# Loads of keys and queries moved ahead of the store of the inverse, and w2 loaded and split one row a tile

## The chip, the cores and the metric

The kernel runs on one core of one Trainium2 chip. The metric is the device time of one execution in microseconds (us); the median of three runs of the kernel before is 261.28 us (261.14 to 261.87). Five engines work side by side: TensorE (PE in the profile), VectorE (DVE), ScalarE (ACT), GpSimd (POOL) and SyncE (SP). SP computes nothing here: it issues nearly all transfers, in program order, and a wait in front of one of its instructions holds back all that follow.

## The reference

Three layers, all in float32 and at float32 accuracy, for two batches of 768 positions:

```python
# 1. attention, 8 heads of 64, each query sees 8 global keys and the last 96
scores = q @ k.T / sqrt(64) - slope[h] * dist          # masked outside
a = exp(scores - max); a = a / (sum(a) + 1e-9)
x = a @ v                                              # heads joined: 512 channels
# 2. gated layer, causal convolution over 5 positions
gate = sigmoid(conv5(x, conv_w)); x = (gate * (x @ w_val)) @ w_out
# 3. gated layer of width 1024, centred convolution over 3 positions
h = relu(x @ w_in); gate = sigmoid(conv3(h, conv_w)); out = (h * gate) @ w_out
```

The second layer's w_out and the third's w_in have nothing between them but a product, so the kernel multiplies them first (W). The third layer's w_out is called w2 here. A float32 product is made of three products with operands split into a high and a low part (w2h and w2l for w2, xh and xl for x, wvh and wvl for w_val).

## The kernel before, in words

**Stages.** PE first makes W (0 to about 34 us). Then comes attention over 12 tiles of 128 queries, t = 0 to 11 (tiles 0 to 5 are batch 0). Then come the layers, in three chunks of 512 positions, until the end.

**One tile of attention.** PE multiplies queries and keys (`qk`, L525), DVE subtracts the bias and finds the extreme (`score`, L982), ACT takes the exponential (`exp_of`, L732), PE turns the probabilities (`turn`, L544 to L547), ACT and DVE copy them out of PSUM (`copy_t0` L739, `copy_t1` L989), PE multiplies by the values (`pv`, L559 and L563), and DVE takes the result to xT (`take_x`, L1005). The rows are not normalised until then. DVE makes the inverse of the row sums (`inverse`), turns it with a 32x32 transpose into one of two buffers (`turn_inverse`, L1001), and SP stores it to memory outside the core (`send_inverse`, L327) and reads it back spread over the partitions (`spread_inverse`, L335, two transfers). POOL multiplies xT by it (`scale_x`, L415).

**What orders these.** The order on every engine is written out by hand, and the engines meet in semaphores:

```python
def turn_inverse(t):            # DVE
    dve.wait_ge(reciprocal_done, t + 1)
    if t >= 2:
        dve.wait_ge(inv_sent[t % 2], 16 * (t // 2))
...
def spread_inverse(t):          # SP
    sp.wait_ge(inv_sent[slot], 16 * (t // 2 + 1))
    if t >= 2:
        sp.wait_ge(x_ready, t - 1)
```

So DVE may not turn the inverse of tile t before the store of tile t - 2 has landed, and SP may not spread that of tile t before its store has landed and POOL has scaled tile t - 2. Keys, queries and values lie in rings of four tiles. `load_q(t + 4)` waits for `qk(t)`, `load_k(t + 4)` for the first half of `qk(t + 1)`, and `load_v(t + 3)` for `pv(t - 1)`.

**POOL.** It copies the last 96 and the global keys of a tile into the window of the next (`key_window(t)`, L404, L408, L409), which `qk(t)` waits for. Between these it splits w2 (`split_w2(k)`, L421 and L423, one row of 128x512 each), splits the first chunk of x (`split_x`, L429 and L431, at t = 6 to 9) and scales x. It does all this in program order, and `split_w2(k)` waits for the transfer of row k of w2. `split_x(0)` waits for all of w2 to be split, as w2 lies under xh and xl.

Of the kernel before, what the change touches and what calls it, by code (L numbers as in the profile page):

```python
# [10 lines left out]
TILES = B * TPB  # L11
CT, FT = C // P, F // P
# [15 lines left out]
RING = 4  # L28
# [11 lines left out]
TAPS_FROM = N // P + 1  # L40
EARLY_STEPS = {t: 1 for t in range(TAPS_FROM + 3, TILES - 1)}
LATE_INVERSES = TILES - 2
SQUARE = 32


def program(nc, A_q, A_k, A_v, A_n, A_wval, A_w1t, A_win, A_w2, A_cw1, A_cw2, A_out):
# [7 lines left out]
    with ctx:  # L54
        def sb(name, shape, dt=f32, where=ctx):
            return where.enter_context(nc.sbuf_tensor(name, shape, dt))
# [70 lines left out]
        total_eps = sb("total_eps", [P, H], where=am)  # L127
        inv = sb("inv", [P, SQUARE], where=am)
        inv_rows = sb("inv_rows", [P, 2, SQUARE], where=am)

# [4 lines left out]
        attention_memory.close()  # L135
        inv_turned = nc.dram_tensor("inv_turned", (TILES, SQUARE, P), f32, kind="Internal").ap()

# [115 lines left out]
        def invT_of(t):  # L253
            return kW[:, 0, 2 * (t % 2):2 * (t % 2) + 2, :].rearrange("p a (b k) -> p (a b) k", b=2) if t >= LATE_INVERSES else invT[:, t % 2, :, :]

        def first_of_batch(t):
            return t % TPB == 0
# [35 lines left out]
        @block.sync  # L293
        def _(sp):
            sp.dma_start(win[:, 0, 0:F // 4], A_win[:, 0, 0:F // 4]).then_inc(start_in[0], 16)
            sp.dma_start(w1t[:, 0, P:C], A_w1t[:, 0, P:C]).then_inc(start_in[1], 16)
            for m in range(1, CT):
                sp.dma_start(w1t[:, m, :], A_w1t[:, m, :]).then_inc(w1_in[m], 16)
            sp.wait_ge(w1_in[2], 32)
            sp.dma_start(wval, A_wval).then_inc(wv_in, 16)  # L300
            sp.dma_start(win[:, :, F // 2:F], A_win[:, :, F // 2:F]).then_inc(win_in, 16)


            def load_q(t):
                if t >= RING:
                    sp.wait_ge(qk_done, 2 * (t - RING) + 2)
                sp.dma_start(q_rows[:, t % RING, :, :], A_q[:, t, :, :]).then_inc(q_in[t % RING], 16)

            def load_k(t):
                if t >= RING:  # L310
                    sp.wait_ge(qk_done, 2 * (t - RING) + 3)
                sp.dma_start(kW[:, t % RING, :, PREV:BAND], A_k[:, t, :, :]).then_inc(k_in[t % RING], 16)

            def load_v(t):
                if t >= RING:
                    sp.wait_ge(pv_done, t - RING + 1)
                slot = t % RING
                sp.dma_start(v_new[0:P - GLOB, slot, :], A_v[GLOB:P, t, :]).then_inc(v_in[slot], 16)
                sp.dma_start(v_new[P - GLOB:P, slot, :], A_v[0:GLOB, t // TPB * TPB, :]).then_inc(v_in[slot], 16)
                if not first_of_batch(t):  # L320
                    sp.dma_start(v_old[0:PREV, slot, :], A_v[P - PREV:P, t - 1, :]).then_inc(v_in[slot], 16)
                    sp.dma_start(v_old[PREV:OLD, slot, :], A_v[0:GLOB, t, :]).then_inc(v_in[slot], 16)

            def send_inverse(t):
                slot = t % 2
                sp.wait_ge(inverse_done, t + 1)
                sp.dma_start(inv_turned[t].rearrange("h (b q) -> b h q", q=SQUARE), inv_rows[:, slot, :]).then_inc(inv_sent[slot], 16)  # L327

            def spread_inverse(t):
                slot = t % 2  # L330
# [3 lines that stand above are left out]
                for e in range(2):  # L334
                    sp.dma_start(invT_of(t)[e * D:(e + 1) * D, :, :], inv_turned[t, e:H:2, :].partition_broadcast(D)).then_inc(invT_in[slot], 16)  # L335

            def load_w2(k):
                sp.dma_start(w2[:, k, :], A_w2[:, k, :]).then_inc(w2_in[k], 16)

            def general_load(m, first=False):  # L340
                tile = g_batch(m) * TPB
                pair = g_pair(m)
                if not first:
                    sp.wait_ge(g_pv, 2 * m)
                    sp.sem_inc(loading, 1)
                for e in range(2):
                    rows = slice(e * D, (e + 1) * D)
                    sp.dma_start(gq[:, e, :], A_q[rows, ds(tile + g_tile(m), 1), ds(pair, 1), :].rearrange("p t h s -> p (t h s)")).then_inc(g_in, 16)
                    sp.dma_start(gk[:, e, :, :], A_k[rows, ds(tile, TPB), ds(pair, 1), :].rearrange("p t h s -> p t (h s)")).then_inc(g_in, 16)
                sp.dma_start(gv[:, :, :], A_v[:, ds(tile, TPB), ds(2 * D * pair, 2 * D)]).then_inc(g_in, 16)  # L350

            with sp.If(banded(sp)):
                for t in range(RING):
                    load_q(t)
                    load_k(t)
                    load_v(t)
                for k in range(FT):
                    load_w2(k)
                for t in range(TILES):
                    send_inverse(t)  # L360
                    if t >= 1 and t - 1 + RING < TILES:
                        load_v(t - 1 + RING)
                    if t + RING < TILES:
                        load_q(t + RING)
                        load_k(t + RING)
                    spread_inverse(t)
            with sp.Else():
                sp.wait_ge(wvl_done, CT)
                general_load(0, first=True)
                for k in range(FT):  # L370
                    load_w2(k)
                with sp.Fori(1, G_STEPS) as m:
                    general_load(m)

            def store(c, ms):
                sp.wait_ge(o_free, CT * c + ms.stop)
                sp.dma_start(A_out[:, c, ms, :], ost(c)[:, ms, :]).then_inc(out_sent[c], 16)

            for c in range(CHUNKS - 1):
                store(c, slice(0, 2))  # L380
                store(c, slice(2, 4))
            store(CHUNKS - 1, slice(0, 2))
            store(CHUNKS - 1, slice(2, 3))
            store(CHUNKS - 1, slice(3, 4))
            for c in range(CHUNKS):
                sp.wait_ge(out_sent[c], 32 if c < CHUNKS - 1 else 48)
# [3 lines left out]
        def _(pool):  # L390
# [26 lines left out]
            def split_w2(k):  # L417
                pool.wait_ge(w2_in[k], 16)
                if k == 0:
                    pool.wait_ge(w_mm, 2 * CT)  # L420
                pool.tensor_copy(w2h[:, k, :], w2[:, k, :]).then_inc(w2h_done, 1)  # L421
                pool.wait_ge(w2h_done, k + 1)
                pool.tensor_tensor(w2l[:, k, :], w2[:, k, :], w2h[:, k, :].bitcast(f32), ALU.subtract).then_inc(w2l_done, 1)  # L423
# [9 lines left out]
            with pool.If(banded(pool)):  # L433
                pool.iota(rel[:, 0:KEYS], pattern=[[-1, KEYS]], base=PREV, channel_multiplier=1,
                          allow_small_or_imprecise_dtypes=True).then_inc(iotas, 1)
                pool.iota(rel[:, KEYS:KEYS + GLOB], pattern=[[-1, GLOB]], base=0, channel_multiplier=1,
                          allow_small_or_imprecise_dtypes=True).then_inc(iotas, 1)
                pool.iota(key, pattern=[[1, GLOB]], base=0, channel_multiplier=0,
                          allow_small_or_imprecise_dtypes=True).then_inc(iotas, 1)
                pool.wait_ge(consts, 2)  # L440
                pool.wait_ge(iotas, 3)
                pool.wait_ge(x_edges, 1)

                for t in range(3):
                    key_window(t)
                for t in range(TILES):
                    if t + 3 < TILES:
                        key_window(t + 3)
                    if t < FT // 2:
                        split_w2(2 * t)  # L450
                        split_w2(2 * t + 1)
                    if X_SPLIT_FROM <= t < X_SPLIT_FROM + CT:
                        split_x(t - X_SPLIT_FROM)
                    if t >= 1:
                        scale_x(t - 1)
                scale_x(TILES - 1)
# [250 lines left out]
        def _(act):  # L707
# [119 lines left out]

            act.wait_ge(x_ready, LATE_INVERSES)

# [435 lines left out]
```

## Time and profile before

| what | before |
|---|---|
| median of 3 runs | 261.28 us |
| profiled execution: time, span | 260.86 us, 259.1 us |
| PE busy | 248.1 us (96%) |
| DVE busy | 183.4 us (71%) |
| ACT busy | 147.8 us (57%) |
| POOL busy | 46.8 us (18%) |
| the chain that ended last, by engine | PE 84%, ACT 9%, DVE 5%, issue 2% |
| granted clock of TensorE | 1.00 over the whole span |

The span runs from the first to the last instruction; the time of that execution is 1.76 us more. Busy shares are means over stages that differ: the rows below are of the stage that the change touches.

### The profile page before, as it was taken

What the parts mean: (1) busy time and instruction counts of PE and PEld (TensorE: products, weight loads), DVE (VectorE), ACT (ScalarE), POOL (GpSimd) and SP (SyncE); (2) the same over time, 40 slices, a digit from 0 to 9 for tenths busy, and PEclk for the clock granted to TensorE, in tenths of its full rate; (3) what the DMA queues carried; (4) which work ended last, traced back from release to release, by engine and by line L of the source; (5) the groups of instructions that cost most, each with busy time, mean ns of one, the idle gap of its engine ahead of it and who ended that gap; (6) DMA issues with size and microseconds to landing.
All of it is one profiled execution on the core that took longest, in us unless ns stands there. A gap on an engine that the chain in (4) does not pass through costs nothing.

```text
span 259.1 us, 4771 instructions
## 1 busy us (share of the span) xinstructions
PE 248.1 (96%) x1702; PEld 199.7 (77%) x1702; DVE 183.4 (71%) x469; ACT 147.8 (57%) x346; POOL 46.8 (18%) x71
## 2 busy tenths in 40 slices
PE   8999989989789899999999999999999999999995
PEld 7644558888688778888888888888888888888883
DVE  0388369998989988989805969986139989990000
ACT  1061649999999854455517058855458559662100
POOL 1002255777478612000000000000000000000000
PEclk9999999999999999999999999999999999999999
DMA  6799957897976120000000000000000004004021
GB/s 204 266 341 270 287 199 202 248 239 229 271 220 202 57 74 4 0 4 0 0 0 3 0 0 0 1 3 0 0 0 3 0 0 162 3 0 162 0 115 47
DMA packets 24636, 24.69 MB, mean 95 GB/s; under 512 B 3732, under 2 KB 16532, under 8 KB 24484
## 3 DMA queue, kind: packets, MB, share of 16 engines
q1 hardware_dynamic: 23460, 23.37, 29.8%
q10 hardware_dynamic: 1152, 1.01, 1.2%
q8 instruction: 14, 0.23, 0.4%
q14 instruction: 10, 0.08, 0.1%
HBM read 21.03 MB, written 3.34 MB: 94 GB/s over the span
## 4 chain that ended last, share of the span: by engine, by line
PE 84%; ACT 9%; DVE 5%; issue 2%
PE ps L592 21%; PE ps L594 21%; PE ps L593 21%; PE ps L478 9%; ACT prob L732 6%; PE ps L559 3%; DVE prob L982 3%; PE ps L525 2%; PE ps L563 2%; ACT probT L739 2%; PE ps L493 2%; PE ps L489 1%; DVE probT L989 1%; DVE xT L1005 1%; ACT Wh L720 0%
## 5 line engine op out<-in xcount | busy, mean ns | idle before, releaser
L732 ACT ACTIVATE prob<-prob,low 128x232 f32<-128x232 f32 (+1 forms) x96 | 44.2, 465 | 4.9 <-DVE low L982 4.8
L1010 DVE SCALAR_TENSOR_TENSOR g<-xT,cw,g 128x512 f32<-128x512 f32 x48 | 34.7, 787 | 1.6 <-ACT g L767 1.6
L838 ACT ACTIVATE h<-ps 128x512 f32<-128x512 f32 x24 | 14.0, 596 | 31.2 <-PE ps L594 31.1
L982 DVE CUSTOM_DVE_ANT_0 prob<-ps,bias 128x232 f32<-128x232 f32 x80 | 28.0, 388 | 1.5 <-PE ps L525 1.5
L559 PE MATMUL ps<-probT,v_new 128*64 128x128 f32 x192 | 19.3, 280 | 6.5 <-ACT probT L739 6.5
L592 PE MATMUL ps<-gh,Wh 128*128 128x512 f32 x64 | 24.9, 389 | 0.0
L593 PE MATMUL ps<-gl,Wh 128*128 128x512 f32 x64 | 24.9, 389 | 0.0
L594 PE MATMUL ps<-gh,Wl 128*128 128x512 f32 x64 | 24.9, 389 | 0.0
L592 PE MATMUL ps<-hghA,w2h 128*128 128x512 f32 x64 | 24.9, 389 | 0.0
L593 PE MATMUL ps<-hglA,w2h 128*128 128x512 f32 x64 | 24.9, 389 | 0.0
L594 PE MATMUL ps<-hghA,w2l 128*128 128x512 f32 x64 | 24.9, 389 | 0.0
L478 PE MATMUL ps<-win,w1t 128*128 128x512 f32 x56 | 24.5, 594 | 0.0
L1172 DVE SCALAR_TENSOR_TENSOR hgA<-h,cw,hgA 128x512 f32<-128x512 f32 x32 | 21.8, 745 | 3.6 <-ACT hgA L850 3.6
L525 PE MATMUL ps<-kW,q_rows 64*128 64x232 f32 (+1 forms) x192 | 20.7, 355 | 0.0
L478 PEld LDWEIGHTS ps<-win,w1t 128*128 128x128 f32 x56 | 10.6, 190 | 12.6 <-issue 12.4
L592 PE MATMUL ps<-xh,wvh 128*128 128x512 f32 x48 | 19.0, 396 | 0.2 <-issue 0.2
L525 PEld LDWEIGHTS ps<-kW,q_rows 64*128 64x128 f32 x192 | 16.6, 186 | 3.0 <-issue 1.9
L594 PE MATMUL ps<-xh,wvl 128*128 128x512 f32 x48 | 18.7, 390 | 0.0
L593 PE MATMUL ps<-xl,wvh 128*128 128x512 f32 x48 | 18.7, 389 | 0.0
L732 ACT ACTIVATION_READ_ACCUMULATOR prob<-prob,low 128x1 f32 x96 | 18.4, 192 | 0.0
L559 PEld LDWEIGHTS ps<-probT,v_new 128*64 128x64 f32 x192 | 11.5, 135 | 8.8 <-issue 8.5
L861 ACT ACTIVATE xT<-ps 128x512 f32<-128x512 f32 x12 | 6.9, 595 | 19.6 <-PE ps L594 19.3
(110 smaller groups left out, 590.1 us busy)
## 6 DMA issues: line engine op xcount, KB each, us to landing
q_rows<-in_q SPq DMA_DIRECT2D x12, 256.0 KB, 4.3
kW<-in_k SPq DMA_DIRECT2D x12, 256.0 KB, 5.4
v_new<-in_v SPq DMA_DIRECT2D x12, 240.0 KB
invT<-inv_turned SPq DMA_DIRECT2D x20, 128.0 KB, 3.4
out<-xT SPq DMA_DIRECT2D x5, 512.0 KB, 2.8
w<-in_w SPq DMA_DIRECT2D x8, 256.0 KB, 9.3
v_old<-in_v SPq DMA_DIRECT2D x10, 192.0 KB
prob<-in_wval SPq DMA_DIRECT2D x1, 1024.0 KB, 4.9
```

The source lines that it names most:

```text
L478: return pe.matmul(WB(i), w1t[:, m, k * P:(k + 1) * P], win[:, m, half * 512:(half + 1) * 512], start=(m == 0), stop=(m == CT - 1))
L525: last = pe.matmul(SC(f, i % 2)[:, i // 2, OLD if first_of_batch(t) else 0:KEYS], q_rows[rows, slot, pair, :], keys, start=True, stop=True)
L559: last = pe.matmul(PO(t)[rows, j, :], v_new[:, slot, cols], new_keys_of(2 * j + e), start=True, stop=first_of_batch(t))
L592: pe.matmul(out, w_hi, x_hi, start=first, stop=False)
L593: pe.matmul(out, w_hi, x_lo, start=False, stop=False)
L594: return pe.matmul(out, w_lo, x_hi, start=False, stop=final)
L732: act.activation(part, part, ACT.Exp, scale=-1.0, bias=low[:, t % 2, i:i + 1], accum_out=total[:, t % 2, i, 0:1]).then_inc(exp_done, 1)
L838: act.activation(h_cols(m, c), pieces(HB(m), c), ACT.Relu).then_inc(relu_done, 1)
L861: act.activation(ost(c)[:, m, :], OB(c, m), ACT.Copy).then_inc(o_free, 1)
L982: dve.tensor_tensor_reduce(prob[:, t % 2, i, cols], SC(f, e)[:, i % HH // 2, cols], table, -SCALE, 3.0e38, ALU.add, ALU.min, low[:, t % 2, ...
L1010: dve.scalar_tensor_tensor(out=pieces(g[:, m, :], c), in0=x_cols(m, c, tap - PAD1), scalar=cw1[:, m, tap:tap + 1], in1=pieces(g[:, m, :], ...
L1172: dve.scalar_tensor_tensor(out=raw, in0=h_cols(m, c, tap - 1), scalar=cw2[:, m, tap:tap + 1], in1=raw, op0=ALU.mult, op1=ALU.add).then_inc ...
```

## The change

Three edits. On SP, `load_q` and `load_k` of tile t + 4 are issued in front of `send_inverse(t)` instead of behind it and the values. Three rows of w2 are loaded before the loop instead of eight, and the other five one a tile behind `spread_inverse(t)`, for t = 0 to 4. On POOL, rows of w2 are split two at t = 0, one each at t = 1 to 4 and two at t = 5, instead of two each at t = 0 to 3.

```diff
+W2_FIRST = 3
+W2_ROWS = {0: (0, 1), 1: (2,), 2: (3,), 3: (4,), 4: (5,), 5: (6, 7)}
...
-                for k in range(FT):
+                for k in range(W2_FIRST):
                     load_w2(k)
                 for t in range(TILES):
+                    if t + RING < TILES:
+                        load_q(t + RING)
+                        load_k(t + RING)
                     send_inverse(t)
                     if t >= 1 and t - 1 + RING < TILES:
                         load_v(t - 1 + RING)
-                    if t + RING < TILES:
-                        load_q(t + RING)
-                        load_k(t + RING)
                     spread_inverse(t)
+                    if t + W2_FIRST < FT:
+                        load_w2(t + W2_FIRST)
...
-                    if t < FT // 2:
-                        split_w2(2 * t)
-                        split_w2(2 * t + 1)
+                    for k in W2_ROWS.get(t, ()):
+                        split_w2(k)
```

On SP, from the store of tile 0's inverse to the spread of tile 1's, the kernel before has these instructions (`v_new` and `v_old` are the values, `w` is w2, `invT` the spread inverse):

```order
L327 DMA inv_turned<-inv_rows 4x32x32
L307 DMA q_rows<-in_q 128x512
L312 DMA kW<-in_k 128x4x128
L335 DMA invT<-inv_turned 64x4x128 x2
L327 DMA inv_turned<-inv_rows 4x32x32
L318 DMA v_new<-in_v 120x512
L319 DMA v_new<-in_v 8x512
L321 DMA v_old<-in_v 96x512
L322 DMA v_old<-in_v 8x512
L307 DMA q_rows<-in_q 128x512
L312 DMA kW<-in_k 128x4x128
L335 DMA invT<-inv_turned 64x4x128 x2
```

The changed kernel has these in the same place:

```order
L309 DMA q_rows<-in_q 128x512
L314 DMA kW<-in_k 128x4x128
L329 DMA inv_turned<-inv_rows 4x32x32
L337 DMA invT<-inv_turned 64x4x128 x2
L340 DMA w<-in_w 128x512
L309 DMA q_rows<-in_q 128x512
L314 DMA kW<-in_k 128x4x128
L329 DMA inv_turned<-inv_rows 4x32x32
L320 DMA v_new<-in_v 120x512
L321 DMA v_new<-in_v 8x512
L323 DMA v_old<-in_v 96x512
L324 DMA v_old<-in_v 8x512
```

Between a spread and the next store stood nothing; now a row of w2, the queries and the keys stand there, and between a store and its spread only the values are left.

On POOL, where tile 4's loop step (`key_window(7)`, `scale_x(3)`) and tile 5's begin, the kernel before has nothing of w2 left. The changed kernel has this there, from the window of tile 7 to the scaling of tile 4:

```order
L412 COPY kW<-kW 128x4x96
L413 COPY kW<-kW 128x4x8
L425 CAST w2h<-w 128x512
L427 TENSOR_TENSOR w2l<-w,w2h 128x512
L419 TENSOR_TENSOR xT<-xT,invT 128x4x128
L412 COPY kW<-kW 128x4x96
L413 COPY kW<-kW 128x4x8
L425 CAST w2h<-w 128x512
L427 TENSOR_TENSOR w2l<-w,w2h 128x512
L425 CAST w2h<-w 128x512
L427 TENSOR_TENSOR w2l<-w,w2h 128x512
L419 TENSOR_TENSOR xT<-xT,invT 128x4x128
```

The two last splits now stand between the window of tile 8 and the scaling of tile 4, and so ahead of the window of tile 9.

## Rows read from the trace of the kernel before

**Rows 1.** Busy us of each engine by stage: attention, layers, end

```profile
36.00:89.00 53.00, 46.43 (x802) 42.21 (x798) 50.21 (x244) 50.80 (x195) 37.09 (x48) 1.00 0.71 203
89.00:214.00 125.00, 124.86 (x600) 103.19 (x601) 96.17 (x139) 67.32 (x98) 4.35 (x6) 1.00 0.02 5
```

**Rows 2.** What SP's queue waited for: us in total, times, longest

```profile
SPq L335 <- DMA inv_turned<-inv_rows: 6.8, 6, 1.8
SPq L333 <- POOL xT L415: 2.1, 3, 1.1
```

**Rows 3.** Timeline of SP: start us, length us, line, transfer

```profile
23.40 3.96 SPq L338 DMA_DIRECT2D w<-in_w  x8
...
37.25 0.61 SPq L327 DMA_DIRECT2D inv_turned<-inv_rows  x1
37.91 0.47 SPq L307 DMA_DIRECT2D q_rows<-in_q  x1
38.42 0.43 SPq L312 DMA_DIRECT2D kW<-in_k  x1
39.29 1.31 SPq L335 DMA_DIRECT2D invT<-inv_turned  x2
41.50 0.55 SPq L327 DMA_DIRECT2D inv_turned<-inv_rows  x1
...
44.57 2.10 SPq L335 DMA_DIRECT2D invT<-inv_turned  x2
46.72 0.56 SPq L327 DMA_DIRECT2D inv_turned<-inv_rows  x1
...
49.38 0.43 SPq L312 DMA_DIRECT2D kW<-in_k  x1
50.31 1.26 SPq L335 DMA_DIRECT2D invT<-inv_turned  x2
51.62 0.56 SPq L327 DMA_DIRECT2D inv_turned<-inv_rows  x1
...
54.37 1.27 SPq L335 DMA_DIRECT2D invT<-inv_turned  x2
...
62.14 0.56 SPq L327 DMA_DIRECT2D inv_turned<-inv_rows  x1
...
65.28 1.26 SPq L335 DMA_DIRECT2D invT<-inv_turned  x2
66.59 0.56 SPq L327 DMA_DIRECT2D inv_turned<-inv_rows  x1
...
71.40 1.26 SPq L335 DMA_DIRECT2D invT<-inv_turned  x2
```

**Rows 4.** Timeline of DVE: the turned inverse of tiles 7 and 9

```profile
70.03 0.21 DVE L1001 STREAM_TRANSPOSE inv_rows<-inv 128x32 f32<-128x32 f32 x1
...
80.90 0.21 DVE L1001 STREAM_TRANSPOSE inv_rows<-inv 128x32 f32<-128x32 f32 x1
```

**Rows 5.** Timeline of POOL: windows of tiles 6 and 9

```profile
55.46 0.21 POOL L404 COPY kW<-kW 128x32 f32<-128x32 f32 x1 [1.18 <-DMA kW<-in_k]
...
69.25 0.51 POOL L408 COPY kW<-kW 128x384 f32<-128x384 f32 x1 [3.25 <-DMA kW<-in_k]
```

**Rows 6.** POOL's busy us in the splits of two rows of w2

```profile
55.50:59.50 4.00, 3.73 (x4) 1.00 0.90 232
```

**Rows 7.** Issue to landing, us, of the keys of tile 9

```profile
DMA to landing us min/median/max: 4.4/4.4/4.4
```

**Rows 8.** Timeline of PE: the first half of `qk(9)`

```profile
73.29 1.05 PE L525 MATMUL ps<-kW,q_rows 64*128 64x232 f32 x8
```

**Rows 9.** Timeline of DVE: steps of the early convolution at t = 8 and 10

```profile
78.41 0.75 DVE L1010 SCALAR_TENSOR_TENSOR g<-xT,cw,g 128x512 f32<-128x512 f32 x1
...
88.96 1.73 DVE L1010 SCALAR_TENSOR_TENSOR g<-xT,cw,g 128x512 f32<-128x512 f32 x1
```

**Rows 10.** Timeline of POOL: the scaling of tile 9

```profile
88.86 1.29 POOL L415 TENSOR_TENSOR xT<-xT,invT 128x512 f32<-128x512 f32 x1 [2.05 <-DMA invT<-inv_turned]
```

## The prediction on record

> **What bounds the kernel now.** I read the stages first. From 89 to 214 us PE is busy 124.86 of 125 us [rows 1], so nothing that POOL or SP does there can shorten the kernel; only the moment at which PE gets there counts. In attention no engine is alone the bound: ACT is busy 50.8 and DVE 50.2 of 53 us, PE 46.4 [rows 1]. The chain that ended last runs over PE, ACT, DVE and a little issue time, and holds no piece of POOL, of SP or of a transfer (table of the profile before). So the things that are moved here all lie in slack today. The reader is to see from this that the change has almost nothing to win, and that its result hangs on whether a slack is used up.
>
> SP's queue is where slack is thin. Of its twelve waits in front of a spread, six were ended by the landing of the stored inverse and three by POOL [rows 2]: SP stands still between a store and its spread, and until now it issued values, queries and keys in that time. Its timeline shows store to spread as 3.07 us for tile 1 (41.50 to 44.57), 3.59 for tile 2, 2.75 for tile 3, 3.14 for tile 5 and 4.81 for tile 6; for tile 0, with an empty queue, 2.04 (37.25 to 39.29) [rows 3]. A spread to the next store takes 1.31 us (50.31 to 51.62) [rows 3].
>
> **The change part by part.**
>
> *Keys and queries in front of the store.* Nothing is added: 0.47 us for queries and 0.43 us for keys [rows 3], 0.90 us together. They leave the time in which the landing hid them and enter the serial part of SP's loop, since the store now stands behind them and the spread must still wait for the store. Their own waits (qk of the tile, half of the next) are over when DVE has made the inverse, so they add none.
>
> *Rows of w2 one a tile.* Eight issues took 3.96 us [rows 3], 0.50 us each. Five of them come between a spread and the next store, for t = 0 to 4, and are serial too.
>
> So let L be store to spread. A loop of SP was 1.31 + L when the inverse was ready. It becomes 1.31 + 0.50 + 0.90 + L = 2.71 + L behind the first five spreads, and 2.21 + L behind the next two. Tile 0's spread stays at 39.29 us, since its store waits for DVE at 37.25 as before [rows 3]. Then spread 5 comes at 39.29 + 5 x 2.71 + 5L = 52.84 + 5L, and spread 7 at 52.84 + 2 x 2.21 + 7L = 57.26 + 7L. Who waits for that? The transfer that ends SP's wait also frees the buffer that DVE's 32x32 transpose writes two tiles later. DVE turns tile 7's inverse at 70.03 and tile 9's at 80.90 [rows 4]. Behind that instruction on DVE stand both copies of turned probabilities, which PE's pv waits for, and the next scores, which ACT waits for: a stall there passes through nearly whole, as DVE and ACT have some 3 us to spare in 53.
>
> The limits are 52.84 + 5L = 70.03, so L = 3.44, and 57.26 + 7L = 80.90, so L = 3.38. Below 3.38 us nothing happens; above it each tenth of a us costs 0.7 us. From tile 8 on no loads stand in front of the store and SP catches up.
>
> What is L then? The mean of the five loaded tiles is (3.07 + 3.59 + 2.75 + 3.14 + 4.81) / 5 = 3.47 us, which costs 57.26 + 24.29 - 80.90 = 0.65 us. Three of the five were ended by something other than the landing (values, queries and keys still being issued, or POOL), so they are upper bounds and the mean is somewhat high. I take 3.43: **+0.4 us**. From below L can be 2.75, which costs nothing; from above 4.0 (between the mean and tile 6), 57.26 + 28.0 - 80.90 = +4.4 us.
>
> Is L longer when keys go first? Keys of tile 9 took 4.4 us to land [rows 7]. If the store cannot land before keys that were issued 0.43 us ahead of it, L is 4.0. Against it: the window of tile 6 could only be copied at 55.46, when its keys, issued at 49.38 [rows 3], had landed [rows 5], while the store of tile 3 was issued at 51.62 and its spread went out at 54.37 [rows 3]. The store had overtaken the keys. So I stay with 3.43.
>
> The Trainium skill, "DMA: Bandwidth & Descriptors", section "Queues, rings and completion order", says that each DMA engine consumes descriptors in ring order, and that a copy is split over k of its row's engines, so that a copy on few engines may complete ahead of one on all. The row agrees with the second half. By the first half alone the store waits behind the keys' share on its own engines, and the sum would be that of L = 4.0, +4.4 us.
>
> *Splits of w2 on POOL.* Same 16 instructions, 3.73 us for two rows [rows 6]. POOL no longer falls behind at t = 1 to 3. At t = 5 two splits stand ahead of the window of tile 9. With L = 3.43, spread 4 is at 39.29 + 4 x 2.71 + 4 x 3.43 = 63.9, the last row of w2 is issued at 65.2 and lands by 69.6 at 4.4 us; its split ends at 71.5, the scaling of tile 4 (1.29) [rows 10] at 72.8, the window (0.51 + 0.2) [rows 5] at 73.5. PE wants it at 73.29 [rows 8]. In the kernel before it began at 69.25. A row of w2 in 2048-byte pieces should land sooner than keys in 512-byte ones, so I set this at nothing, with 0.2 us as the other end.
>
> *Earlier keys* gain nothing: only POOL waited for them, and PE never for a window.
>
> Sum: 260.86 + 0.4 = 261.3 us by the profiled execution; against the median, 0.42 us higher, **261.7 us**.
>
> **The rivals.**
>
> *A: slack just holds (my forecast), 0.47.* L near 3.4, loss 0 to 0.78.
>
> *B: the store lands late, 0.32.* L of 3.6 gives 57.26 + 25.2 - 80.90 = +1.6, 3.8 gives +3.0, 4.0 gives +4.4: about 264.3 us. It decides from L = 3.49. For it: the 4.81 of tile 6 and the landing of keys; w2 adds five rows to a stage whose transfers are busy 0.71 of the time [rows 1]. Against it: the overtaking above.
>
> *C: POOL late for the window of tile 9, 0.08.* PE waits instead of DVE. If w2's last row needs 6 us, 73.5 + 1.6 = 75.1 against 73.29: +1.8, 263.1 us.
>
> *D: POOL in the way of DVE, 0.06.* The convolution step at 88.96 took 1.73 us where that at 78.41 took 0.75 [rows 9], and POOL's scaling ran from 88.86 [rows 10]. DVE waited about 1.0 us for it. If shifted POOL work meets the steps at t = 8 and 9, which lie in the chain, that costs up to 2 x 1.0: 263.3 us at most. The Trainium skill, "SBUF — State Buffer", has this as an exclusive lock between GpSimd and a VectorE instruction with two SBUF inputs; the row agrees.
>
> *E: faster, 0.07.* The same collision goes away, as the spreads of tiles 8 and 9 no longer wait behind keys, and xT of tile 10 comes 1.0 us sooner: 260.3 us, if PE waited for it. It decides only if PE stood still there, and PE is busy right from 89 us [rows 1].
>
> **How the numbers follow.** A measurement of this kernel can tell about 0.3% (0.78 us) from no change. Faster is E, 0.07; within is A, 0.47; slower is B, C and D, 0.46. The range: half of E lies below 260.7, and B above L = 4.0 (about 0.1) lies over 265.7, so 260.7 to 265.7 us leaves out no more than 2 in 10. A alone is 260.9 to 262.1.
>
> **What would show it.** Right: spreads of tiles 5 and 7 near 70.0 and 81.3; idle time of at most half a us ahead of DVE's transposes of tiles 7 to 9; the window of tile 9 copied near 73; PE entering its full stretch at 89.1 to 89.8. B shows as DVE waiting for the stored inverse, 1 us or more a tile; C as PE waiting for POOL at qk(9); D as convolution steps of over 1.2 us. The sum is wrong above all if L moves: it enters seven times.

## The result, and the profile after

The changed kernel takes 266.65 us (median of 4 runs, 265.94 to 268.83) against 261.21 us before: ratio 1.0217, 95% interval 1.0152 to 1.0283. That is 5.4 us slower, where I had forecast 0.4 us and closed the range at 265.7. The 261.21 us are the median of four executions of the kernel before; three of them made the 261.28 us given ahead of the prediction. The profiled execution took 267.28 us, with a span of 265.5 us.

The page of the changed kernel, part 4 (the chain that ended last, by engine) now names transfers and SP's queue, which were not in it before:

```profile
PE 78%; DMA 9%; SPq 4%; ACT 4%; DVE 2%; issue 2%; DVEq 0%
```

Busy time by stage, in the columns of [rows 1]: attention, cut where PE's full stretch begins, and the layers:

```profile
36.50:95.50 59.00, 49.10 (x784) 44.42 (x784) 49.39 (x236) 50.66 (x193) 34.35 (x44) 0.94 0.66 192
95.50:221.00 125.50, 125.40 (x603) 103.63 (x604) 96.07 (x137) 67.87 (x99) 6.35 (x7) 1.00 0.03 8
```

The layers are as they were, 125.40 of 125.5 us busy. All of the loss is in attention. PE's full stretch begins at 95.60 us in this trace and began at 89.14 before: 6.5 us, against 6.4 us in the span.

SP's timeline of the changed kernel, to lay beside [rows 3]: L329 stores tile t's inverse, L337 spreads it, L340 is a row of w2.

```profile
38.58 1.31 SPq L337 DMA_DIRECT2D invT<-inv_turned  x2
39.93 0.60 SPq L340 DMA_DIRECT2D w<-in_w  x1
40.57 0.43 SPq L309 DMA_DIRECT2D q_rows<-in_q  x1
41.04 0.43 SPq L314 DMA_DIRECT2D kW<-in_k  x1
41.52 0.56 SPq L329 DMA_DIRECT2D inv_turned<-inv_rows  x1
...
45.48 1.27 SPq L337 DMA_DIRECT2D invT<-inv_turned  x2
...
48.39 0.56 SPq L329 DMA_DIRECT2D inv_turned<-inv_rows  x1
...
52.57 1.25 SPq L337 DMA_DIRECT2D invT<-inv_turned  x2
...
56.07 0.56 SPq L329 DMA_DIRECT2D inv_turned<-inv_rows  x1
...
59.60 1.27 SPq L337 DMA_DIRECT2D invT<-inv_turned  x2
...
62.52 0.57 SPq L329 DMA_DIRECT2D inv_turned<-inv_rows  x1
...
66.78 1.26 SPq L337 DMA_DIRECT2D invT<-inv_turned  x2
...
69.69 0.57 SPq L329 DMA_DIRECT2D inv_turned<-inv_rows  x1
...
74.46 1.27 SPq L337 DMA_DIRECT2D invT<-inv_turned  x2
...
87.26 1.26 SPq L337 DMA_DIRECT2D invT<-inv_turned  x2
```

The last of these lines is the spread of tile 7. From the first spread to the sixth SP needs 35.9 us, 7.18 us a tile; before it was 26.0 us, 5.20 us a tile. The tile itself takes about 5.0. For tiles 1 to 5, store to spread is 3.96, 4.18, 3.53, 4.26 and 4.77 us, 4.14 in the mean. From 56 to 88 us SP's queue waited for nothing but stores of the inverse to land. View of waits of SP in that window:

```profile
SPq L337 <- DMA inv_turned<-inv_rows: 8.4, 5, 2.0
```

DVE's timeline shows who pays. These are the transposes of tiles 6, 7 and 9, to lay beside [rows 4], each with its idle time and what ended it:

```profile
66.85 0.21 DVE L1004 STREAM_TRANSPOSE inv_rows<-inv 128x32 f32<-128x32 f32 x1 [1.71 <-DMA inv_turned<-inv_rows]
74.54 0.21 DVE L1004 STREAM_TRANSPOSE inv_rows<-inv 128x32 f32<-128x32 f32 x1 [2.75 <-DMA inv_turned<-inv_rows]
...
87.34 0.21 DVE L1004 STREAM_TRANSPOSE inv_rows<-inv 128x32 f32<-128x32 f32 x1 [0.90 <-DMA inv_turned<-inv_rows]
```

The transpose of tile 7 stands 0.08 us behind spread 5 (74.46): the same landing lets both go. That of tile 9 stands 0.08 us behind spread 7 (87.26). This is the wait that the prediction named as rival B. B was priced at 264.3 us (L of 3.6 to 4.0), and 266.65 came. From that transpose to PE's full stretch it is 8.26 us (87.34 to 95.60); before it was 8.24 (80.90 to 89.14). So all that the stretch is late, tile 9's transpose was late already. Two more waits, from the view of waits of the changed kernel (total us, times, longest), were not there before, ACT on POOL's scaling of tile 3 and POOL on the last row of w2:

```profile
POOL w2h L425 <- DMA w<-in_w: 3.2, 1, 3.2
...
ACT g L770 <- POOL xT L419: 1.7, 2, 1.0
```

### The profile page after: what moved, and what is told of

It is laid out like the page before. It is cut to its first block, busy times and chain, and to the rows that moved or that the text cites. A ratio compares the mean times of both kernels' runs of the same rounds, so it can differ in the third digit from the quotient of the medians.

```text
span 265.5 us, 4771 instructions
## 1 busy us (share of the span) xinstructions
PE 250.5 (94%) x1702; PEld 201.6 (76%) x1702; DVE 183.1 (69%) x469; ACT 148.4 (56%) x346; POOL 47.2 (18%) x71
## 4 chain that ended last, share of the span: by engine, by line
PE 78%; DMA 9%; SPq 4%; ACT 4%; DVE 2%; issue 2%; DVEq 0%
PE ps L595 21%; PE ps L596 21%; PE ps L597 20%; PE ps L481 9%; DMA inv_turned<-inv_rows 7%; ACT prob L735 3%; PE ps L562 2%; SPq L337 2%; PE ps L528 2%; DMA w1t<-in_w1t 1%; PE ps L566 1%; PE ps L496 1%; DVE prob L985 1%; ACT probT L742 1%; SPq L314 1%
## 5 line engine op out<-in xcount | busy, mean ns | idle before, releaser
L1013 DVE SCALAR_TENSOR_TENSOR g<-xT,cw,g 128x512 f32<-128x512 f32 x48 | 34.0, 772 | 1.6 <-ACT g L770 1.6
L562 PE MATMUL ps<-probT,v_new 128*64 128x128 f32 x192 | 20.1, 289 | 10.4 <-DVE probT L992 6.2
L528 PE MATMUL ps<-kW,q_rows 64*128 64x232 f32 (+1 forms) x192 | 22.6, 378 | 0.0
L528 PEld LDWEIGHTS ps<-kW,q_rows 64*128 64x128 f32 x192 | 17.9, 200 | 3.5 <-issue 1.4
```

Source lines behind the costliest of these rows:

```text
L528: last = pe.matmul(SC(f, i % 2)[:, i // 2, OLD if first_of_batch(t) else 0:KEYS], q_rows[rows, slot, pair, :], keys, start=True, stop=True)
L562: last = pe.matmul(PO(t)[rows, j, :], v_new[:, slot, cols], new_keys_of(2 * j + e), start=True, stop=first_of_batch(t))
L1013: dve.scalar_tensor_tensor(out=pieces(g[:, m, :], c), in0=x_cols(m, c, tap - PAD1), scalar=cw1[:, m, tap:tap + 1], in1=pieces(g[:, m, :], ...
```

## The experiments

Twelve kernels were run. "Stage" is the time from the start of the first store of an inverse to the start of PE's full stretch, both from the trace: 89.14 - 37.25 = 51.9 us for the kernel before and 95.60 - 36.54 = 59.1 us for the changed one. It leaves out that the first store comes between 36.5 and 37.5 us in these executions, whatever the kernel. "Cadence" is one fifth of the time from spread 0 to spread 5. Stage and cadence are of one trace a kernel. The ratios of e1 to e12 are to executions of the kernel before in the same round, whose medians were 260.75 us (e1 to e4), 261.21 (e5 to e8), 260.81 (e9 to e11) and 260.73 (e12); so they are not the quotients of the column. e9's median takes in one execution of 267.35 us; the other three took 262.49, 262.57 and 265.00.

| kernel | median us | ratio, 95% interval | stage us | cadence us |
|---|---|---|---|---|
| before | 261.2 | | 51.9 | 5.20 |
| changed | 266.65 | 1.0217 (1.0152 to 1.0283) | 59.1 | 7.18 |
| e1 keys first alone | 262.98 | 1.0091 (1.0063 to 1.012) | 53.5 | 6.11 |
| e2 w2 spread alone | 264.75 | 1.0146 (1.0092 to 1.02) | 56.1 | 5.93 |
| e3 POOL's splits alone | 261.35 | 1.0025 (0.9998 to 1.0051) | 52.8 | 5.44 |
| e4 changed, four buffers | 265.82 | 1.0182 (1.0141 to 1.0222) | 58.9 | 7.39 |
| e5 changed, w2 while SP waits | 264.52 | 1.0144 (1.0105 to 1.0183) | 55.3 | 6.51 |
| e6 e4, last split later | 267.09 | 1.0235 (1.0203 to 1.0267) | 57.9 | 7.27 |
| e7 e2, last split later | 264.40 | 1.0107 (1.0046 to 1.0169) | 55.9 | 6.43 |
| e8 e1, four buffers | 260.89 | 0.9982 (0.9962 to 1.0002) | 51.9 | 5.99 |
| e9 changed, w2 from POOL | 263.79 | 1.0114 (1.0047 to 1.0182) | 54.2 | 6.46 |
| e10 e9, four buffers | 262.25 | 1.0052 (1.0025 to 1.0078) | 54.1 | 6.51 |
| e11 e2, w2 from POOL | 262.11 | 1.0046 (1.0012 to 1.008) | 52.9 | 5.61 |
| e12 e1 and small issues | 263.50 | 1.0128 (1.0062 to 1.0195) | 54.5 | 6.25 |

**e1: keys and queries first, alone.**

```diff
                 for t in range(TILES):
+                    if t + RING < TILES:
+                        load_q(t + RING)
+                        load_k(t + RING)
                     send_inverse(t)
...
-                    if t + RING < TILES:
-                        load_q(t + RING)
-                        load_k(t + RING)
```

> Only the first edit: keys and queries in front of the store, w2 loaded and split as before. Theory 1 (SP's loop is serial: what stands between a spread and the next store adds to store-to-spread L, and DVE's transpose of tile t waits for the store of tile t-2): L is about 3.9 us with the keys ahead of the store, a loop is 2.2 + 3.9 = 6.1 us against a tile of 5.0, spread 7 comes at about 82 us where DVE wants it at 80.9: +1 to +1.5 us, 262.2 to 262.8. Theory 2 (the rows of w2 load the transfer engines in this stage and that alone makes the store late): L falls back to 3.4, no wait of DVE, 261.2.

Ratio 1.0091, about 2.4 us, somewhat more than either theory had. The loop is longer by about what was moved into its serial part: spread to store takes 2.44 to 2.47 us in four of the first five loops, where the shortest took 1.31 before, and store to spread is 3.47, 2.96, 3.70, 3.65 and 3.82 us for tiles 1 to 5, 3.52 in the mean, not the 3.9 that I had expected. The same tiles of the kernel before have 3.36. Whether the keys ahead of a store make it land a little later is not shown by this: of those five tiles before, only tile 2's wait can have been ended by the landing, the others' spreads stood behind SP's own issues (tiles 1 and 5) or behind POOL (tiles 3 and 4), so their landings may have been earlier. DVE waited once. View of waits of e1:

```profile
DVE inv_rows L1001 <- DMA inv_turned<-inv_rows: 1.5, 1, 1.5
...
ACT g L767 <- POOL xT L415: 0.5, 1, 0.5
```

That wait stands in front of tile 9's transpose, at 82.79 us, 0.08 us behind spread 7 (82.71). PE's full stretch begins 8.26 us later, as in the changed kernel. e5 and e9, below, show the same chain: their spread 7 comes at 84.10 and 82.43 us, the transpose 0.08 and 0.07 us behind it, the stretch 8.26 and 8.27 us behind that. These are three kernels of different loss, and each time the stretch is late by what spread 7 is late.

**e2: rows of w2 one a tile, alone.** The changed kernel with the order of `send_inverse`, `load_v`, `load_q`, `load_k` put back.

> Only the second edit: rows of w2 loaded one a tile behind the spread and split one a tile; keys and queries behind the store and the values as before. Theory 1: the loop is 1.8 + L with L still 3.0 to 3.6, at most 5.3 us; SP falls behind by 0.3 us a tile at worst, no wait of DVE, within 0.3 us of 261.2. Theory 2: L above 4 us, DVE waits, slower by 2 us or more.

Theory 1 as I had put it falls here: the edit alone costs 1.5% (the first edit alone 0.9%; the intervals overlap). But theory 2's signs are missing too: the mean of store to spread is 3.65 us for tiles 1 to 5, and DVE does not wait for a store. What waits is PE, for a window of keys, and ACT, for tile 3's scaling. View of waits of e2:

```profile
PE ps L528 <- POOL kW L413: 1.4, 1, 1.4
ACT g L770 <- POOL xT L419: 1.3, 1, 1.3
```

With the old order the keys come last in SP's loop. A row of w2 in each loop makes that loop 5.93 us instead of 5.20, and by tile 9 the keys are asked for late. Those of tile 9 are asked for at 67.12 us instead of 64.75, and then they also take 7.2 us to land instead of 4.4. So of the 5.1 us that they land late, 2.4 come from SP's loop and 2.8 from a slower landing. One row even cost SP 1.59 us to issue, where the others took 0.60. Timeline of SP of e2:

```profile
45.20 1.59 SPq L340 DMA_DIRECT2D w<-in_w  x1
46.83 0.56 SPq L329 DMA_DIRECT2D inv_turned<-inv_rows  x1
...
63.82 0.60 SPq L340 DMA_DIRECT2D w<-in_w  x1
```

On POOL the splits then stand ahead of the late windows: the window of tile 9 is copied at 74.37 us, after a wait for its keys, where it was 69.25 before [rows 5]. View of POOL of e2:

```profile
67.36 0.61 POOL L425 CAST w2h<-w 128x512 fp32r<-128x512 f32 x1
68.06 1.28 POOL L427 TENSOR_TENSOR w2l<-w,w2h 128x512 fp32r<-128x512 f32 x1
...
71.21 1.28 POOL L419 TENSOR_TENSOR xT<-xT,invT 128x512 f32<-128x512 f32 x1
74.37 0.50 POOL L412 COPY kW<-kW 128x384 f32<-128x384 f32 x1 [1.88 <-DMA kW<-in_k]
```

Here rival D shows as well: DVE's convolution steps at t = 8 and 9 took 1.85 and 1.15 us (0.75 before), 1.5 us more together. Their share of e2's loss was not isolated.

**e3: POOL's order of splits, alone.** All of w2 loaded ahead of the loop, `W2_ROWS` as in the change.

> Only POOL's order of splits (two, one, one, one, one, two rows); all of w2 still loaded ahead of the loop, keys and queries as before. Theory 1 and 2: no difference, 261.2 within 0.3 us. Theory 3 (the two splits at tile 5 hold up the window of tile 9 or meet DVE's convolution steps): 0.8 us or more slower.

Ratio 1.0025, its interval reaching from 0.9998 to 1.0051. The order of splits by itself costs at most some 1.3 us, and about 0.65 in the mean, which is more than theories 1 and 2 had and less than theory 3; none of them is settled. The trace has theory 3's second half in small, DVE's convolution steps at t = 8 and 9 at 1.07 and 1.35 us, where they took 0.75 before (78.41 and 83.69):

```profile
77.71 1.07 DVE L1011 SCALAR_TENSOR_TENSOR g<-xT,cw,g 128x512 f32<-128x512 f32 x1
...
83.32 1.35 DVE L1011 SCALAR_TENSOR_TENSOR g<-xT,cw,g 128x512 f32<-128x512 f32 x1
```

**e4: the changed kernel with four buffers for the turned inverse.**

```diff
-        inv_rows = sb("inv_rows", [P, 2, SQUARE], where=am)
+        inv_rows = sb("inv_rows", [P, 4, SQUARE], where=am)
...
-                if t >= 2:
-                    dve.wait_ge(inv_sent[t % 2], 16 * (t // 2))
+                if t >= 4:
+                    dve.wait_ge(inv_sent[t % 4], 16 * (t // 4))
```

> The changed kernel, with four buffers and four semaphores for the turned inverse in place of two, so that DVE's transpose of tile t waits for the store of tile t-4. Theory 1: DVE's 5.4 us of waits for the stored inverse vanish, though SP's loop is as long as before (6 to 7 us a tile): 261 to 262.5 us, the rest from the first tap on ACT that waits for tile 3's scaling and from POOL's last scalings. If the loss came from late windows on POOL, the time stays above 264.

DVE's wait for the store is gone from the trace, and the time is nearly the same (1.0182, the intervals overlap), where theory 1 had expected 261 to 262.5 us. The loss moved to the next gates. View of waits of e4:

```profile
POOL w2h L426 <- DMA w<-in_w: 3.4, 1, 3.4
...
PE ps L529 <- POOL kW L414: 3.3, 2, 2.0
...
ACT g L771 <- POOL xT L420: 2.1, 1, 2.1
```

So the DVE wait is not the cause but the gate that happens to close first. A loop of SP of 7.2 to 7.4 us per tile of 5.0 stopped the core at another place.

**e8: keys first with four buffers** (e1 with e4's edit).

> Only the first edit (keys and queries in front of the store), with four buffers for the turned inverse. With two buffers it cost 2.2 us, and DVE waited once for 1.5 us. If that wait is the whole loss, the time is 261 to 261.8; if POOL's late scaling (ACT waited 0.5 us) passes on to more, 262 or more.

Ratio 0.9982: nothing of e1's loss is left, though SP's loop is as slow as in e1 (5.99 us). DVE waits for no store, and ACT's wait for POOL is 0.8 us, so at that pace the other gates cost next to nothing before the loads end. The whole price of the first edit goes with DVE's wait.

**e6 and e7: the last row of w2 split behind the window of tile 9** (`5: (6,), 6: (7,)`), in e4 and in e2.

> The changed kernel with four buffers for the turned inverse, and the last row of w2 split behind the window of tile 9 instead of ahead of it. In the run with four buffers alone PE waited 3.3 us for windows and ACT 2.1 us for tile 3's scaling. If the row of w2 that lands late holds up the window of tile 9 (gate 2), PE's wait goes and the time falls by about 2 us to 263 to 264.5; what is left is ACT's wait (gate 1). If the window is late for its own keys, nothing changes (265.8).

> Only the second edit (rows of w2 one a tile), keys and queries as before, but the last row split behind the window of tile 9. If the splits ahead of that window caused the loss of the second edit alone (264.75), PE's wait of 1.4 us for the window goes and 1.5 to 3 us come back: 262 to 263. If not, 264.5 or more.

Neither gave back what was expected (267.09 after 265.82, 264.40 after 264.75). In e6 the window then stood behind the scaling of tile 4, which waited 2.98 us for its late spread. In e7 the keys of tile 8 were late themselves: POOL waited 3.72 us for them. The order on POOL only chooses which late transfer is met first. View of waits of e7:

```profile
POOL kW L412 <- DMA kW<-in_k: 16.9, 7, 3.7
...
PE ps L528 <- POOL kW L413: 4.6, 3, 2.0
```

**e5: the rows of w2 issued while SP waits for the store.**

```diff
-                    spread_inverse(t)
                     if t + W2_FIRST < FT:
                         load_w2(t + W2_FIRST)
+                    spread_inverse(t)
```

> The changed kernel, but each row of w2 is issued behind the values, in the time in which SP waits for the stored inverse, and no longer between the spread and the next loads. Serial loop (theory 1): each of the first five loops is 0.6 us shorter, and the row lands 3 us sooner for POOL: spread 5 at about 69 to 70 us, spread 7 at 81: DVE waits 1 us at most, 262 to 264 us. If the amount of transfers is what counts (theory 2), no gain over 266.65.

264.52 us, half a us above what was expected: 2 us come back, with the same rows on the same queue, and the slowest of its executions (265.56) is under the fastest of the changed kernel (265.94). DVE's waits fall from 5.4 to 3.2 us, where 1 at most was expected; spread 5 comes at 71.75 us and spread 7 at 84.10.

**e9, e10 and e11: the five rows asked for by POOL**, at the start of its step for each tile; e10 with four buffers, e11 with keys and queries as before.

```diff
                     spread_inverse(t)
-                    if t + W2_FIRST < FT:
-                        load_w2(t + W2_FIRST)
...
                 for t in range(TILES):
+                    if t + W2_FIRST < FT:
+                        k = t + W2_FIRST
+                        pool.dma_start(w2[:, k, :], A_w2[:, k, :]).then_inc(w2_in[k], 16)
```

> The changed kernel, but the five late rows of w2 are asked for by POOL (at the start of its step for each tile) and no longer by SP. The same bytes move in the same stage; SP's loop loses 0.6 us or more a tile and the first five stores no longer stand behind a row. Theory 1 (SP's serial loop): the loss falls to about that of keys and queries first alone, 262.5 to 263.5 us. Theory 2 (amount of transfers in this stage): it stays at 265.5 or more.

> The same with four buffers for the turned inverse. Theory 1: no gate is left, 260.9 to 262 us, as with keys and queries first and four buffers. Theory 2: 264 or more, with PE waiting for windows.

> The second edit alone (rows of w2 one a tile; keys and queries as before), with the five rows asked for by POOL. On SP each row's issue took 0.6 to 1.8 us, and the keys, last in the loop, were asked for 4 us late. Theory 1: with the issue off SP, keys are asked for as before and the loss of 3.5 us falls to under 1 us: 261 to 262. Theory 2: 264 or more.

The bytes move in the same stage, on another queue, and most of the second edit's price is gone: from 1.0217 to 1.0114 in the changed kernel, from 1.0146 to 1.0046 in the edit alone. All three medians lie 0.1 to 0.3 us above the range of theory 1. Theory 2, the amount of transfers wherever they are issued, falls as the main cause. It is not nothing: keys took 6.0 us to land in e11 (median of 36 to 90 us) as in e2 (6.1), where it was 4.4 before. A rest of some 0.5% stays in e10 and e11. In e9 DVE waited 0.7 us once and ACT 1.6 us for a scaling. In e10 gates are left after all: ACT waited 3.6 us for POOL's scalings and PE 1.6 us for windows.

**e12: e1 with a small transfer in the place of each row of w2.**

```diff
                     spread_inverse(t)
+                    if t < 5:
+                        sp.dma_start(scratch[:, 3 * t:3 * t + 3], A_w2[:, t, 0:3]).then_inc(scratch_in, 16)
+                sp.wait_ge(scratch_in, 80)
```

> Keys and queries first, all of w2 loaded ahead of the loop and two buffers (the run of the first edit alone, 2.3 us slower than before), and behind each of the first five spreads a transfer of 1.5 KB into a tile that nobody reads: it takes SP's issue time and moves next to nothing. If SP's issue time is what the rows of w2 cost (0.6 us a tile, five tiles, all ahead of the wait that already binds), the loss grows by 2 to 3 us: 265 to 266. If the rows' bytes are what costs, the time stays at 263.

263.50 us (1.0128), between the two expectations and nearer to "the bytes"; its interval overlaps that of e1. Timeline of SP of e12 (L369 is the small transfer):

```profile
41.03 0.60 SPq L369 DMA_DIRECT2D to_bytes<-in_w  x1
41.67 0.43 SPq L308 DMA_DIRECT2D q_rows<-in_q  x1
42.15 0.43 SPq L313 DMA_DIRECT2D kW<-in_k  x1
42.62 0.57 SPq L328 DMA_DIRECT2D inv_turned<-inv_rows  x1
```

The small issue takes SP 0.60 us as the row does, and spread to store is 2.93 us (39.69 to 42.62) as in the changed kernel (2.94). Against e1 that is only 0.47 us more (2.45), not 0.60: the first issue behind a spread takes 0.60 us whatever it is, and when a row or the small transfer is the first, the queries behind it take 0.43. But store to spread is 3.86, 2.90, 4.05, 2.94 and 2.92 us, 3.33 in the mean, where it is 4.14 with the rows.

So a row costs SP's loop twice: about 0.5 us to issue, and some 0.6 to 0.8 us more until the store lands (4.14 against 3.52 in e1 and 3.33 in e12). The second part repeats: with a row ahead of the keys and the store the mean is 4.14, 4.24 (e4) and 4.00 (e6), without it 3.52, 3.30 (e8) and 3.33 (e12). In the changed kernel itself tiles 6 and 7, whose stores have no row ahead, have 3.04 and 4.09 us, as in e1 (3.03 and 4.10). How much of it is the row's place ahead of the store on the same queue, and how much the bytes as such, is not shown. With the same rows behind the store (e5) the mean is 3.84, and on POOL's queue 3.45 (e9) and 3.82 (e10), between the two groups.

## Why the prediction was wrong

**The frame held.** The layers did not change, nothing was gained by earlier keys, the loss lies in attention and comes from SP's serial loop, and DVE's transpose of tile t is released by the store of tile t - 2. The price formula held too: the loss was to be spread 7 less 80.90, and with the measured spread 7 that is 87.26 - 80.90 = 6.4 us, just what the span lost (e1: 1.8 and 1.9; e5: 3.2 and 3.3; e9: 1.5 and 1.6). DVE's waits add up to only 5.4 us, but the formula does not need them. That the store overtakes keys was read rightly from [rows 3] and [rows 5]. It did not settle the first half of the rule that the prediction quotes from the Trainium skill ("DMA: Bandwidth & Descriptors", section "Queues, rings and completion order"), that each DMA engine consumes descriptors in ring order: with a row of w2 there as well the store did land later.

**The step that failed is "So I stay with 3.43".** L was read from tiles in which no row of w2 stood ahead of the store, and was then used where one did. I had weighed keys ahead of the store, not the 256 KB that the same change puts there. By the sum, spread 7 was to come at 57.26 + 7 x 3.43 = 81.27 us and came at 87.26, 5.99 later. The terms, over the seven loops:

- seven times L: 27.83 instead of 24.01 us, +3.82. Of this +3.55 falls on tiles 1 to 5, which have a row ahead (4.14 instead of 3.43 each), and +0.27 on tiles 6 and 7, which have none;
- seven times spread to store: 20.85 instead of 17.97 us, +2.88. Four loops with a row took 2.91 to 2.94 instead of 2.71. The row was sized about right (0.47 of 0.50), the keys and queries were not: they cost 1.14 us (2.45 in e1 less 1.31), not 0.90. The rest are two single places: in one loop SP stood 0.40 us ahead of the queries at 54.91 and the keys took 0.69 to issue, and the last spread's issue took 2.05 us instead of 1.26;
- the first spread 0.71 us earlier, -0.71.

The mean was also low by its own rows. It left out tile 4 of the kernel before, which is loaded like the others and has 4.24 us (its wait was ended by POOL, 1.1 us). Timeline of SP before:

```profile
56.59 0.56 SPq L327 DMA_DIRECT2D inv_turned<-inv_rows  x1
...
60.83 1.26 SPq L335 DMA_DIRECT2D invT<-inv_turned  x2
```

With it six tiles have 3.60 us, which by the same formula costs 1.6 us instead of 0.4. I had written that each tenth of a us of L costs 0.7 us; with so steep a slope, rival B deserved more than 0.32 and a range that reached past L = 4.0.

**The second edit was priced in the changed kernel only by its issue.** Alone it costs 1.5% (e2), where theory 1 expected nothing: it slows the loop that asks for keys and the keys' landing, and PE meets that at the window of tile 9. Rival C had the place (POOL late for that window, 1.8 us). In the full change C is hidden behind B: POOL waited 3.2 us for the last row of w2 and PE did not wait for the window. It shows once B is removed (e4).

**Rivals A and E** did not happen. **D** did not happen in the changed kernel: the convolution steps at t = 8 and 9 took 0.75 us each, and its sign was over 1.2. It shows in e2, e3 and e4 (1.71 us at t = 9). View of DVE of the changed kernel:

```profile
83.87 0.75 DVE L1013 SCALAR_TENSOR_TENSOR g<-xT,cw,g 128x512 f32<-128x512 f32 x1
...
90.14 0.75 DVE L1013 SCALAR_TENSOR_TENSOR g<-xT,cw,g 128x512 f32<-128x512 f32 x1
```

**What stays open.** PE's granted clock was 1.00 throughout before, and fell in attention after. Windows of the changed kernel:

```profile
65.00:67.50 2.50, 0.05 (x2) 0.00 (x1) 0.79 (x5) 2.29 (x9) 0.83 (x3) 1.00 0.78 244
67.50:70.00 2.50, 2.47 (x24) 2.04 (x26) 2.41 (x12) 2.20 (x9) 1.66 (x2) 0.81 0.56 142
70.00:72.50 2.50, 2.50 (x27) 2.15 (x24) 1.29 (x8) 1.97 (x7) 0.07 (x1) 0.51 0.93 265
```

PE had been busy 0.05 of 2.5 us, waiting for the copies behind DVE's stalled transpose, and then ran near the lower of its two levels (1.2 of 2.4 GHz) for some us. In the profiled execution this cost nothing that can be seen: SP, whose loop sets spread 7, waited for no engine from 56 to 88 us, and from tile 9's transpose to PE's full stretch it is 8.26 us, against 8.24 before. The four executions with mean clocks of 0.987, 0.993, 0.993 and 0.979 took 267.28, 265.94, 266.03 and 268.83 us, so lower clock and longer time go together there. In e5 and e12 they do not: 264.16 us at 1.0 and 264.14 at 0.993, and 263.68 at 1.0 and 263.06 at 0.992. What makes the four executions differ stays open, as only one has a trace. Nor was it isolated where the rest of 0.5% in e10 and e11 goes; POOL's order of splits, which both share with e3 (1.0025), may be a part. And it stays open why a store with a row ahead lands late, by its place in the queue or by the bytes.

## What to carry to other kernels

When a queue issues in order and waits for its own transfer once a loop, add up that loop (issues between the wait's end and the next store, plus the landing) and compare it with the period of the work it serves. What was moved from behind the store to ahead of it, or added there, was paid here again each turn, once the loop was clearly the longer one. Removing the first wait that shows (four buffers in e4) did not help while the loop stayed at 7.4 us; shortening the loop did (e5, e9, e11), and buffers sufficed where the lag was short enough to be ridden out (e8). A latency read from a trace holds for what stood ahead of it in that trace.

## What the runs showed of the hardware

From the issue of a 16 KB store to the spread that waited for it took 2.0 us for tile 0 (3.2 in e12), 3.3 to 3.5 us in the mean of five tiles with 512 KB of keys and queries just ahead (e1, e8, e12), and 4.0 to 4.2 us with 256 KB of w2 ahead of these (changed kernel, e4, e6). A transfer of 1.5 KB took SP 0.60 us to issue, as long as one of 256 KB of the same 128 rows. The same issue of a row took SP 0.60 us in most places, and 1.54 to 1.84 us in four (one in e2, three in e7).
